# Attention inside a MoE and SoLU kernel: q and v on 128 partitions, v reordered through DRAM, v products five steps behind the scores

### What is the reference?

```python
batch, n_heads, seq, head_dim = (8, 8, 576, 64)
def _attn_ref(q, k, v):
    pool = 8; Sp = S // pool                      # 72 pooled positions
    k_p = k.reshape(B, H, Sp, pool, D).mean(axis=3)
    v_p = v.reshape(B, H, Sp, pool, D).mean(axis=3)
    scores = scale * np.matmul(q, k_p.transpose(0, 1, 3, 2))
    scores = scores - np.max(scores, axis=-1, keepdims=True)
    attn = np.exp(scores)
    attn = attn / (np.sum(attn, axis=-1, keepdims=True) + 1e-09)
    return np.matmul(attn, v_p).astype(np.float32)

x = attn_out.transpose(0, 2, 1, 3).reshape(B * S, H * D)   # 4608 x 512
x = _moe_ref(x, ...)      # logits = x @ w_gate + bias, argmax, gate * relu(x @ w1[e]) @ w2[e]
return _moe2_ref(x, ...)  # h * softmax(h), LayerNorm, @ w_out
```

### What does the change do?

The values are loaded like the keys, flat over 128 partitions in three pieces, pooled there (one sum instead of two), written to DRAM (v_key) and read back with the 72 pooled positions on the partitions (v_lay), from where DVE copies them into v_pool. The queries of a pair come in two DMAs (four for the first pair, in two chunks of positions), with the two batches on alternate partitions, and the copy of the transposed queries out of PSUM puts them apart again. The values product of step n-5 stands in step n, and two of them in each of the last steps; the transposed exponentials have six buffers instead of two. ACT issues both DMAs of the values' way through DRAM, and waits in its own order for what they need. The loops are written out over 36 steps, keys of the next pair are turned one step later, the store of a pair is issued seven steps later than its last score, and three small loads of constants are issued in step 9.

```diff
+    LAG = 5
+    RING = LAG + 1
...
+    values_at, reached = [], 0
+    for n in range(STEPS):
+        many = min((n >= LAG) + (n >= STEPS - LAG), n - reached)
+        values_at.append(tuple(range(reached, reached + max(many, 0))))
+        reached += max(many, 0)
+    values_left = range(reached, STEPS)
+    turn_at = {n - 1: done // J for n in range(STEPS) for done in values_at[n] if done % J == 0}
+    assert len(turn_at) == PAIRS
...
+    v_key = nc.dram_tensor("v_key", [PAIRS, 2 * H * SP, D], F32).ap()
...
-        v_raw = [at(f"v_raw{b}", [SP, H, POOL * D], V_AT + b * WB)[:, :, :] for b in range(2)]
+        v_raw = at("v_raw", [P, R, POOL * D], V_AT)[:, :, :]
+        v_sum = at("v_sum", [P, R, D], V_AT + KB)
-        v_sum = small("v_sum", [SP, 2, H, D])
+        v_lay = small("v_lay", [SP, 2, H, D])
-        probsT = small("probsT", [SP, 2, H, P])
+        PTB = H * P * 4
+        ring_at = [KV_AT + 2 * WB - 2 * PTB, KV_AT + 2 * WB - PTB, V_AT + 2 * WB - 2 * PTB, V_AT + 2 * WB - PTB]
+        assert KB + 2 * R * D * 4 <= 2 * WB - 2 * PTB
+        probsT = [at(f"probsT{i}", [SP, H, P], here) for i, here in enumerate(ring_at)]
+        probsT += [small(f"probsT{i}", [SP, H, P]) for i in range(len(ring_at), RING)]
...
-            q_v = q.rearrange("(m b) h (p j) d -> m b p h (j d)", b=2, j=J)
+            q_v = q.rearrange("(m b) h (p j) d -> m b p h j d", b=2, j=J)
             k_v = k.rearrange("(m b) h s d -> m (b h s d)", b=2)
-            v_v = v.rearrange("(m b) h (p i) d -> m b p h (i d)", b=2, i=POOL)
-
-            def load_keys(m):
-                flat = k_v[m].rearrange("(p r n) -> p r n", p=P, r=R)
+            v_v = v.rearrange("(m b) h s d -> m (b h s d)", b=2)
+
+            def load_flat(x_v, m, raw, landed):
+                flat = x_v[m].rearrange("(p r n) -> p r n", p=P, r=R)
                 for c in range(K_PARTS):
                     rs = slice(c * RK, (c + 1) * RK)
-                    eng.dma_start(k_raw[:, rs, :], flat[:, rs, :]).then_inc(k_in[c], 16)
-
-            def load_queries(m):
-                for h in range(H):
-                    for b in range(2):
-                        eng.dma_start(q_raw[b * HB:(b + 1) * HB, h, :, :].rearrange("p j d -> p (j d)"), q_v[m, b][:, h, :])\
-                           .then_inc(q_in, 16)
+                    eng.dma_start(raw[:, rs, :], flat[:, rs, :]).then_inc(landed[c], 16)
+
+            def load_queries(m, js, landed):
+
+                for b in range(2):
+                    eng.dma_start(q_raw[b:P:2, :, js, :].rearrange("p h j d -> p h (j d)"),
+                                  q_v[m, b][:, :, js, :].rearrange("p h j d -> p h (j d)")).then_inc(landed[b], 16)
 
             for a in range(2):
                 eng.sem_inc(x_out[a], 16)
             for m in range(PAIRS):
                 if m >= 1:
                     eng.wait_ge(k_summed, m)
-                load_keys(m)
+                load_flat(k_v, m, k_raw, k_in)
+                if m == 0:
+                    load_queries(m, CHUNK[0], q_in[m])
+                    load_queries(m, CHUNK[1], q_rest_in)
+                else:
+                    eng.wait_ge(q_first_ok, 1)
+                    eng.wait_ge(q_ok, m)
+                    load_queries(m, slice(0, J), q_in[m])
                 if m >= 1:
-                    eng.wait_ge(q_ok, m + 1)
-                load_queries(m)
-                for b in range(2):
-                    if m >= 1:
-                        eng.wait_ge(v_pooled[b], m)
-                        eng.wait_ge(v_summed[b], m)
-                    eng.dma_start(v_raw[b], v_v[m, b]).then_inc(v_in[b], 16)
+                    eng.wait_ge(v_summed, K_PARTS * m)
+                load_flat(v_v, m, v_raw, v_in)
...
-            def pool_values(m, b):
-                eng.wait_ge(v_in[b], 16 * (m + 1))
-                used = [(pv_done, (m // 2 - 1) * STEPS + (m % 2 + 1) * J)] if m >= 2 else []
-                read = [(vT_full, 2 * (m - 1) + b + 1)] if m >= 1 else []
-                pool_tokens(eng, pool_step, steps, v_raw[b], [(v_pool[:, m % 2, b, :, 0:D], v_pooled[b], used),
-                                                              (v_sum[:, b, :, :], v_summed[b], read)])
-
-            pool_values(0, 0)
+            def order_queries(m, js):
+
+                eng.tensor_copy(q_sb[:, m % 2, js, :, :].rearrange("p j h d -> p h j d"), q_raw[:, :, js, :]).then_inc(q_ok, 1)
+
+            for b in range(2):
+                eng.wait_ge(q_rest_in[b], 16)
+            order_queries(0, CHUNK[1])
+            first = slice(0, RK)
+            eng.wait_ge(v_in[0], 16)
+            pool_tokens(eng, pool_step, steps, v_raw[:, first, :], [(v_sum[:, first, :], v_summed, [])])
             for m in range(1, PAIRS):
                 for c in range(K_PARTS):
                     eng.wait_ge(k_in[c], 16 * (m + 1))
-                last_turn = (m - 1) // 2 * BANK0_USES + k_turn[(m - 1) % 2 * NP + NP - 1]
-                pool_tokens(eng, pool_step, steps, k_raw, [(k_sum[:, :, 0, :], keys_step, [(b0_full, last_turn + 1)]),
+                pool_tokens(eng, pool_step, steps, k_raw, [(k_sum[:, :, 0, :], keys_step, [(b0_full, k_turn[m - 1, NP - 1] + 1)]),
                                                            (k_sum[:, :, 1, :], k_summed, [])])
-                eng.wait_ge(q_in, 16 * 2 * H * (m + 1))
+                for b in range(2):
+                    eng.wait_ge(q_in[m][b], 16)
                 if m >= 2:
-                    eng.wait_ge(b0_full, (m - 2) // 2 * BANK0_USES + q_turn[m % 2 * J + J - 1] + 1)
-                eng.tensor_copy(q_sb[:, m % 2, :, :, :].rearrange("p j h d -> p h j d"), q_raw[:, :, :, :]).then_inc(q_ok, 1)
-                for b in range(2):
-                    pool_values(m, b)
+                    eng.wait_ge(b0_full, q_turn[(m - 2) * J + J - 1] + 1)
+                order_queries(m, slice(0, J))
+                for c in range(K_PARTS):
+                    eng.wait_ge(v_in[c], 16 * (m + 1))
+                pool_tokens(eng, pool_step, steps, v_raw, [(v_sum[:, :, :], v_summed, [(v_kept, 16 * m)])])
+                eng.sem_inc(v_summed, K_PARTS - 1)
...
+            def score(n):
+
+                eng.wait_ge(b0_read, max(q_turn[n], k_turn[n // J, NP - 1]) + 1)
+                if n > 0:
                     eng.wait_ge(shift_done, n)
                 for g in range(HP):
                     for b in range(2):
                         h = 2 * g
                         last = eng.matmul(scores[b * HB:(b + 1) * HB, h // QUAD, h % QUAD:h % QUAD + 2, :].rearrange("p h s -> p (h s)"),
...
+            def values(n):
+                m = n // J
+                if n % J == 0:
+                    eng.wait_ge(vw_ok, 2 * m + 2)
+                    eng.wait_ge(v_copied, m + 1)
+                if n > 0:
                     eng.wait_ge(norm_done, n)
                 for h in range(H):
                     if h % QUAD == 0:
                         eng.wait_ge(pT_read[h // QUAD], n + 1)
                     for b in range(2):
-                        last = eng.matmul(pv[b * HB:(b + 1) * HB, h // QUAD, h % QUAD, :], probsT[:, s % 2, h, b * HB:(b + 1) * HB],
-                                          v_pool[:, s // J, b, h, :], start=True, stop=True)
+                        last = eng.matmul(pv[b * HB:(b + 1) * HB, h // QUAD, h % QUAD, :], probsT[n % RING][:, h, b * HB:(b + 1) * HB],
+                                          v_pool[:, m % 2, b, h, :], start=True, stop=True)
...
+            def values_transposed(m, b):
+
+                if b == 0:
+                    eng.wait_ge(v_laid, 16 * (m + 1))
+                else:
+                    eng.wait_ge(vw_ok, 2 * m + 1)
                 for g in range(HP):
-                    last = eng.transpose(bank7_vt[:, g, :], v_sum[:, b, 2 * g:2 * g + 2, :].rearrange("p h d -> p (h d)"),
+                    last = eng.transpose(bank7_vt[:, g, :], v_lay[:, b, 2 * g:2 * g + 2, :].rearrange("p h d -> p (h d)"),
...
+            for n in range(STEPS):
+                m, j = n // J, n % J
+                if n + 1 < STEPS:
+                    score(n + 1)
+                if n in turn_at:
+                    values_transposed(turn_at[n], 0)
+                if n - 1 in turn_at:
+                    values_gate(turn_at[n - 1], 1)
+                for done in values_at[n][:-1]:
+                    values(done)
+                probs_transposed(n)
+                if n in turn_at:
+                    values_gate(turn_at[n], 0)
+                if n + 2 < STEPS:
+                    queries_transposed(n + 2)
+                if n in turn_at:
+                    values_transposed(turn_at[n], 1)
+                for done in values_at[n][-1:]:
+                    values(done)
+                if m + 1 < PAIRS and j in KEYS_AT:
+                    keys_transposed(m + 1, j - KEYS_AT[0])
+            for n in values_left:
+                values(n)
...
+            def queries_out(n):
```

(180 more changed lines are left out.)

154 lines of the change are left out of this document (24 added, 130 removed).

### What did one profiled run look like?

The page is one execution under the profiler, slowest core; times in us unless marked ns, Lnnn a source line. Parts: engine busy times, 40 slices in busy tenths (PEclk is TensorE's granted clock), DMA queues, the critical chain, the costliest instruction groups (busy, mean ns, idle before and its releaser), DMA issues.

```text
span 1143.0 us, 20305 instructions
## 1 busy us (share of the span) xinstructions
PE 1065.5 (93%) x7414; PEld 927.2 (81%) x7414; DVE 551.5 (48%) x1378; ACT 374.6 (33%) x608; POOL 250.5 (22%) x237
## 2 busy tenths in 40 slices
PE   2699898299999999999999998999999999999997
PEld 1588787189999999999999986888888888888886
DVE  2466567741124111211421116776677677677674
ACT  2365564222123122112421112433333333333342
POOL 1798850435241000100110001000100100100100
PEclk9999999589999999999999999999999999999999
DMA  9999921393115111111111001111111111111110
GB/s 238 205 221 269 285 109 75 146 350 121 37 37 203 45 45 37 55 46 46 37 45 56 28 29 38 46 37 46 46 37 46 46 37 46 45 38 37 47 35 28
DMA packets 40422, 97.67 MB, mean 85 GB/s; under 512 B 7488, under 2 KB 7488, under 8 KB 39872
## 3 DMA queue, kind: packets, MB, share of 16 engines
q1 hardware_dynamic: 19648, 48.76, 15.1%
q10 hardware_dynamic: 14816, 28.98, 6.7%
q0 software_dynamic: 5920, 19.40, 5.9%
HBM read 64.59 MB, written 32.54 MB: 85 GB/s over the span
## 4 chain that ended last, share of the span: by engine, by line
PE 90%; DVE 3%; DMA 2%; POOL 1%; issue 1%; ACT 1%; SPq 1%; ACTq 0%; POOLq 0%; DVEq 0%
PE bank L871 6%; PE bank L872 6%; PE bank L873 6%; PE bank L888 6%; PE bank L887 6%; PE bank L892 6%; PE bank L956 6%; PE bank L937 6%; PE bank L932 6%; PE bank L957 6%; PE bank L961 6%; PE bank L933 6%; PE bank L762 4%; PE bank L736 3%; PE bank L747 3%; PE bank L947 3%
## 5 line engine op out<-in xcount | busy, mean ns | idle before, releaser
L1411 DVE SCALAR_TENSOR_TENSOR reluT_lo<-bank,reluT_hi 128x512 fp32r<-128x512 f32 x76 | 51.9, 690 | 312.5 <-ACT reluT_hi L1140 310.7
L871 PE MATMUL bank<-xT_hi,w_hi 128*128 128x256 f32 x608 | 173.0, 285 | 1.6 <-DVE xT_lo L1404 1.6
L872 PE MATMUL bank<-xT_lo,w_hi 128*128 128x256 f32 x608 | 172.9, 284 | 0.0
L873 PE MATMUL bank<-xT_hi,w_lo 128*128 128x256 f32 x608 | 172.9, 284 | 0.0
L887 PE MATMUL bank<-w_hi,reluT_hi 128*128 128x512 f32 x304 | 120.0, 395 | 0.0
L871 PEld LDWEIGHTS bank<-xT_hi,w_hi 128*128 128x128 f32 x608 | 117.6, 193 | 2.7 <-issue 2.0
L888 PE MATMUL bank<-w_lo,reluT_hi 128*128 128x512 f32 x304 | 118.5, 390 | 0.0
L872 PEld LDWEIGHTS bank<-xT_lo,w_hi 128*128 128x128 f32 x608 | 117.6, 193 | 0.7
L873 PEld LDWEIGHTS bank<-xT_hi,w_lo 128*128 128x128 f32 x608 | 117.6, 193 | 0.0
L956 PE MATMUL bank<-wout_hi,hidT_hi 128*128 128x512 f32 x288 | 115.1, 400 | 0.8 <-ACT hidT_hi L1205 0.8
L932 PE MATMUL bank<-win_hi,rowsT_hi 128*128 128x512 f32 x288 | 112.3, 390 | 1.5 <-ACT rowsT_hi L1198 1.5
(11 more groups left out here) (189 smaller groups left out, 1942.0 us busy)
## 6 DMA issues: line engine op xcount, KB each, us to landing
raw<-in_moe_w_dram SPq DMA_DIRECT2D x6, 2048.0 KB, 7.7
y_slot<-y_res ACTq DMA_DIRECT2D x38, 256.0 KB, 2.0
k_raw<-in_k_dram SPq DMA_DIRECT2D x12, 768.0 KB, 21.2
q_raw<-in_q_dram SPq DMA_DIRECT2D x64, 144.0 KB, 13.1
v_raw<-in_v_dram SPq DMA_DIRECT2D x8, 1152.0 KB
x_tok<-x_pair ACTq DMA_DIRECT2D x4, 2304.0 KB, 11.4
out_dram<-res ACTq DMA_DIRECT2D x36, 256.0 KB, 2.0
y_slot<-zero_row SPq DMA_DIRECT2D x1, 3584.0 KB, 33.7
```

Of the source, the lines that this page charges most:

```text
L871: eng.matmul(hT_bank[g][:, f % 2, :], w1_hi[:, c, chunk], xT_hi[:, c, :], start=(c == 0), stop=False)
L872: eng.matmul(hT_bank[g][:, f % 2, :], w1_hi[:, c, chunk], xT_lo[:, c, :], start=False, stop=False)
L873: last = eng.matmul(hT_bank[g][:, f % 2, :], w1_lo[:, c, chunk], xT_hi[:, c, :], start=False, stop=(c == KD - 1))
```

### How long did it take before?

| | us |
|---|---|
| device time, median of 3 runs | 1145.88 |
| lowest and highest of the 3 | 1138.98, 1150.66 |
| span of the profiled execution, first to last instruction | 1143.0 |
| PE busy in the span | 1065.5 |
| DVE busy in the span | 551.5 |
| ACT busy in the span | 374.6 |
| POOL busy in the span | 250.5 |
| the end of the last values product of the attention, on the chain of waits | 196.8 |

### What happened to the run time?

The edit cost 2.6% of the run time.

The changed kernel is slower: 1175.84 us, median of 4 executions (1170.33 to 1177.59), against 1143.39 us for the kernel before beside it. The ratio is 1.0265, with a 95% interval of 1.023 to 1.030. The profiled execution took 1177.59 us; its span is 1175.7 us.

What follows compares the result with a forecast made beforehand. TensorE is nearly full from about 50 us, so only its holes can be filled, with supply the second limit. 8 + 3.5 - 2, about 10 us saved, gives 1136 us, range 1126 to 1147 with 8 chances in 10.

Steps and rivals of the forecast that it cites:

- the price of the trip: Values' way through DRAM: named only as a deduction from about 6 us of DMA time saved per pair, without a size.
- The sum: Whole forecast: 8 us at the start, plus 3.5 from later TensorE waits, minus 2 at the end, about 10 us saved.
- The hole closes, 8 of 9.63 us: Start of the kernel: TensorE's 9.63 us wait for pooled v closes through the five-step lag, 8 us saved.
- The supply argument: Loads: v at the keys' rate, 290 instead of 160 GB/s, ends part of TensorE's later waits, 3 to 4 us saved.
- The end of the attention: Last steps: about five owed values products, two in a step, run at VectorE's pace, 2 us lost.
- The way to the other side: Each pair's first step: ScalarE blocks until v is pooled; if DMA delivers no sooner, 1151 us; no separate chance given.

### Why was the prediction wrong?

The prediction was about 10 us faster, 1136 us; measured were 32 us slower, 1175.84 against 1143.39, outside the range of 1126 to 1147. The main cause is the read of the pooled values back from DRAM: it ran beside bulk loads on another DMA queue and took 16.9 us in the first pair of batches and 19.6 in the second, and TensorE stood 14.1 us for it and then worked for a time at 1.2 GHz. With one wait added, so that the next values (and what follows them on the bulk queue) were not loaded until the read had landed, the read took 3.3 us and the kernel 1143.07 us, 32.8 us less; the attention ended 33.4 us sooner. (Times of different groups of runs are compared here to about 3 us: the kernel before took 1143.39 to 1146.40 us beside them.)

- The step that failed is the price of the trip. The sum took 6 us per pair off the load of the values "less the trip through DRAM" and put no number to the trip. Written and read it took 22.3 us in the first pair and 26.4 in the second; with the loads held, 2.1 and 3.3 us in the first. The bytes are few (288 KB each way); the read is 1152 rows of 256 bytes, and it shares the 16 DMA engines with a queue that moved 6.4 MB during the first read and 7.0 during the second. The short rows are a large part: with rows of 4096 bytes instead (which leaves out the right order of the values), beside the same loads, the first read's last packet moved 7.6 us after the issue instead of 16.1. Even with the trip made cheap, the kernel was 3 us faster than the one before and not 10; the next points say why.
- A part of the diff that the prediction passed over did more than most it named. Three loads of constants, 48 KB together, were moved to step 9, ahead of the second read in the same queue; they bring about 1500 packets. Moved back to the start, that read took 11.0 us instead of 19.6 and the kernel 1159.41 us, 16.4 us less (13.7 at the end of the attention).
- "The hole closes, 8 of 9.63 us": it did not. ScalarE waits in its own order for the pooled values before it copies the queries of the third step, which the prediction saw, but it allowed 1.6 us and it was 10.1 us on TensorE. Behind it lay a clash of VectorE and GpSimd that the trace of the kernel before showed and the prediction did not read: there GpSimd's add of 72x512 took 1.26 us at 35.65 us and 3.30 us right after it, beside VectorE's adds. In the changed kernel two adds of VectorE that take 1.54 us alone took 7.01 beside large adds of GpSimd. With the trip moved to SyncE a hole of 8.65 us stayed; with GpSimd's keys held back as well it closed, and the kernel took 1138.34 us instead of 1142.80. The Trainium skill says it too (SBUF — State Buffer, section "SBUF: two separate sides": VectorE with two SBUF inputs and GpSimd take a shared port pair as a lock, for a whole instruction); the trace agrees, with 4.13 us for an add that takes 0.97 us alone. By these rows, as an estimate, 5.5 us (7.01 less 1.54) belonged in the sum against the gain.
- The supply argument was right and beside the point. In the window 12 to 24 us the changed kernel moved 407 GB/s, the kernel before 236. But a read with small packets suffers from just that: the faster the bulk queue runs, the more stands in its way. The Trainium skill has the rule (DMA: Bandwidth & Descriptors, section "Queues, rings and completion order": each engine takes turns between queues, packet by packet). A packet is there a batch of descriptors; the profile's packets here are single rows. By such turns a queue of short rows crawls beside one of long ones; the trace agrees in part: with 84 packets instead of 1164 the first read was through in less than half the time, but the second, with no constants ahead either, still took 8.0 us, against 3.3 for short rows with the loads held, so turns do not explain all of it.
- The clock was left out. TensorE fell to 1.2 GHz when it idled, and stayed there for a while when work resumed: 80 matmuls in 12 us at a clock of 0.50, where the kernel before did 184 at 1.00. Its price, an estimate, comes from the two kernels that differ only in the wait that held the loads: of the 33.4 us by which the attention ended sooner, 18.0 were idle time and 15.4 were TensorE's busy time for the same products, 152.61 us instead of 168.05 at a mean clock of 0.96 instead of 0.86.
- The end of the attention was priced at 2 us lost, with two products in each of the last steps at VectorE's pace, and is about that. A doubled step takes 5.41 us (205.85 to 211.25 us), and its work on TensorE 4.8 us (2 x 1.18 for the values, 0.98, 1.00 and 0.44 for scores and transposes), so five cost about 3 us.
- The way to the other side was named (ScalarE blocks until the values are pooled, 1151 us, with no working shown for that time) with the wrong reason: it took the DMA engines to deliver no sooner. They delivered much sooner; the 72-row read-back, not v, came last.

What stays open: of the 32.7 us between the spans 5.9 lie behind the expert tiles, where the diff touches nothing. From the dummy products (products that nothing reads, between the expert tiles and the last stage) to the end every changed kernel of this study took 468 to 476 us, and the one profile of the kernel before 465.5. In the two fastest versions GpSimd's first gather of the last stage started 6.9 and 7.5 us after the last store of the expert tiles was issued, in the kernel before 3.7. No run was made on that. In the fastest version (trip issued by SyncE, constants at the start, keys held, the copy on ScalarE, a lag of four) the attention gains 16 us (routing at 185.1 instead of 201.4 us) and the time 10.5 us. That this is about the gain that was predicted is chance: it took five edits that the prediction did not have in mind.

### What carries over to other kernels?

Price a trip through DRAM by what else is in flight when it runs, not by its bytes: a dependent transfer of short rows wants the engines to itself, and holding the bulk loads, by 5.6 us in the first pair and some 22 in the second, cost nothing here and saved 33. Where the loads can't wait, a layout that gives the read long rows is the next thing to try; it was only timed here, with the values in the wrong order, and with the constants moved as well the kernel took 1152.39 us. Look at what stands ahead of it in its own queue too; a few KB in 4-byte pieces are a thousand packets. And think twice before an engine that others wait for in every step issues a DMA whose inputs are late: the queue of an engine that only issues (SyncE here) holds up nothing but the loads behind it, which had time here. On its own that move was level with holding the loads (1142.80 against 1143.07 us); it paid only together with the keys held back.

### What did the runs show of the hardware?

- The layout over 128 partitions raised the loads from 236 to 407 GB/s (12 to 24 us); the 72- and 64-partition loads of the kernel before kept the DMA engines just as busy (share 1.07 against 1.03) and moved little more than half as much.
- VectorE's copy of 72x1024 took 0.68 us alone and 5.47 us when GpSimd's add of 128x2304 had started 0.16 us before it. ScalarE's copy of the same took 1.06 us in all four pairs.
- A read-back of 288 KB in 1152 rows: 3.3 us with the DMA engines idle, 16.9 us beside 6.4 MB of bulk loads. In rows of 4096 bytes beside such loads its last packet moved 7.6 us after the issue. The first packet moved 1.0 us after the issue with the engines idle and 2.6 to 3.7 us after it beside the loads, with short rows and long ones alike.
- The sixteen products of a score took 2.19 us at a granted clock of 0.50 and 1.20 us at 1.00.
